# Early expert tiles: first layer computed with the weights stationary and the tile's rows moving

## What was changed

For the two early tiles alone, the new `e_hidden` forms the first layer in transposed shape: a 128 by 128 piece of w1 is the stationary operand, the 128 rows of the tile (xsT) are the moving one, and the result lands in the bank that the transposes used to fill. A half is then 4 pieces of hidden columns, by 4 pieces of the contraction, by 3 part products, each a matmul of 128 moving columns. The relu of h2 and the transposes of h2 go; the relu is taken where the high and the low part are formed (`hidden_relu`, `hidden_rest`). The loop over the later tiles stays as it was, apart from the counts that its waits name. TensorE's code for the early tiles also waits on `early_ok`.

```diff
--- before.py
+++ after.py
@@ -290,6 +290,7 @@
         STATE = (2, 3)
         XS, DOWN = 4, 5
         HT = (2, 3)
+        DIRECT = EARLY
 
         def score_bank(sl, r):
             return 2 * (sl % 2) + r
@@ -658,12 +659,17 @@
                     nc.scalar.copy(y_sb[:, r, :], bank[4 + r][:, :]).then_inc(y_act, 1)
 
             def relu_half(tile):
-                act.wait_ge(e_up[0], tile + 1)
+                act.wait_ge(e_up[0], tile - DIRECT + 1)
                 nc.scalar.activation(h2[:, 0:HALF], bank[0][:, :], ACT.Relu).then_inc(e_relu[0], 1)
 
             def hidden_hi(half, tile):
                 act.wait_ge(e_htr[half], tile + 1)
                 nc.scalar.copy(h2T[:, 0, half * (K2 // 2):(half + 1) * (K2 // 2), :], heads(HT[half])).then_inc(e_hThi[half], 1)
+
+            def hidden_relu(half, tile):
+                act.wait_ge(e_htr[half], tile + 1)
+                nc.scalar.activation(h2T[:, 0, half * (K2 // 2):(half + 1) * (K2 // 2), :], heads(HT[half]),
+                                     ACT.Relu).then_inc(e_hThi[half], 1)
 
             def rows_hi(tile):
                 act.wait_ge(xs_tr, tile + 1)
@@ -679,19 +685,17 @@
                 mlp(blk)
 
             last_T(0)
-            relu_half(0)
             last_T(2)
-            hidden_hi(0, 0)
+            hidden_relu(0, 0)
             split_early(1, PIECES - 1)
             logits_copy(EB, 6)
             rows_hi(1)
-            hidden_hi(1, 0)
+            hidden_relu(1, 0)
             shifted_exp(ET, NT, 2)
             gate_exp(ET, NT, 2)
 
-            relu_half(1)
-            hidden_hi(0, 1)
-            hidden_hi(1, 1)
+            hidden_relu(0, 1)
+            hidden_relu(1, 1)
             rows_hi(EARLY)
             act.wait_ge(tabs_ok, 1)
             nt = act.value_load(ends_i[0:1, E - 1:E], min_val=MINT, max_val=MAXT)
@@ -979,8 +983,14 @@
                 nc.vector.tensor_tensor(h2T[:, 1, ks, :], heads(HT[half]), h2T[:, 0, ks, :].bitcast(F32),
                                         ALU.subtract).then_inc(e_hTlo[half], 1)
 
+            def hidden_rest(half, tile):
+                ks = slice(half * (K2 // 2), (half + 1) * (K2 // 2))
+                dve.wait_ge(e_hThi[half], tile + 1)
+                nc.vector.scalar_tensor_tensor(h2T[:, 1, ks, :], heads(HT[half]), 0.0, h2T[:, 0, ks, :].bitcast(F32),
+                                               ALU.max, ALU.subtract).then_inc(e_hTlo[half], 1)
+
             def relu_half(tile):
-                dve.wait_ge(e_up[1], tile + 1)
+                dve.wait_ge(e_up[1], tile - DIRECT + 1)
                 nc.vector.tensor_scalar(h2[:, HALF:F2], bank[1][:, :], 0.0, None, ALU.max).then_inc(e_relu[1], 1)
 
             def result(buf, tile, scale):
@@ -997,11 +1007,10 @@
 
             for r in (1, 3):
                 last_T(r)
-            hidden_lo(0, 0)
-            relu_half(0)
+            hidden_rest(0, 0)
             split_early(1, PIECES - 1)
             rows_lo(1, XS)
-            hidden_lo(1, 0)
+            hidden_rest(1, 0)
             block_logits(EB, 7)
             dve.wait_ge(rows_out, 16 * NT)
             choose(ET, NT, 2)
@@ -1063,9 +1072,8 @@
             dve.wait_ge(slot_mm, 1)
             link(nc.vector.tensor_reduce(slot_sum[:, :], bank[7][:, 0:2 * NTAB].rearrange("p (c t) -> p t c", c=2), AX.X, ALU.add))
             nc.vector.tensor_scalar(slot_tok[:, :], slot_sum[:, :], float(N), None, ALU.add).then_inc(slots_ok, 1)
-            hidden_lo(0, 1)
-            relu_half(1)
-            hidden_lo(1, 1)
+            hidden_rest(0, 1)
+            hidden_rest(1, 1)
             dve.wait_ge(dve_step, b)
             b = step(nc.vector.tensor_tensor(scale_rest[:, 1, late], scale_rest[:, 0, late], scale_parts[:, 1, late], ALU.subtract))
 
@@ -1340,6 +1348,18 @@
                 if js[-1] == J - 1:
                     ins.then_inc(e_up[half], 1)
 
+            def e_hidden(e, half, chunks):
+                bk = bank[HT[half]]
+                for f in chunks:
+                    col = half * HALF + f * P
+                    for j in range(J):
+                        for a, c in THREE:
+                            ins = nc.tensor.matmul(bk[:, f * P:(f + 1) * P], wexp[:, e, j, c, col:col + P], xsT[:, a, j, :],
+                                                   start=(j == 0 and (a, c) == THREE[0]),
+                                                   stop=(j == J - 1 and (a, c) == THREE[2]))
+                if chunks[-1] == HALF // P - 1:
+                    ins.then_inc(e_htr[half], 1)
+
             def e_downward(wts, kts, tile):
                 for kt in kts:
                     if kt % (K2 // 2) == 0:
@@ -1354,7 +1374,7 @@
                     ins.then_inc(e_down, 1)
 
             def hidden_T(half, tile):
-                pe.wait_ge(e_relu[half], tile + 1)
+                pe.wait_ge(e_relu[half], tile - DIRECT + 1)
                 transposes(HT[half], h2[:, half * HALF:(half + 1) * HALF], e_htr[half])
 
             def last_T(r):
@@ -1370,18 +1390,16 @@
             pe.wait_ge(sq_ok, KT * NB)
             pe.wait_ge(xsTlo_ok, 1)
             pe.wait_ge(elo, early_count(0, J - 1))
-            e_upward(wts, 0, range(J))
+            pe.wait_ge(early_ok, 1)
+            e_hidden(0, 0, range(4))
             for r in (2, 3):
                 last_T(r)
-            e_upward(wts, 1, range(J // 2))
-            hidden_T(0, 0)
-            e_upward(wts, 1, range(J // 2, J))
+            e_hidden(0, 1, range(4))
             tile_logits(EB, 6, yT_last)
             pe.wait_ge(xe_in[1], 16)
             transposes(XS, xs_early[:, 1, :], xs_tr)
             pe.wait_ge(elo, early_count(0, PIECES - 1))
             e_downward(wts, range(1), 0)
-            hidden_T(1, 0)
             pe.wait_ge(logT_ok, NB)
             logits_back(7)
             e_downward(wts, range(1, 6), 0)
@@ -1392,19 +1410,17 @@
             wts = wexp[:, 1:2]
             pe.wait_ge(xsTlo_ok, 2)
             pe.wait_ge(elo, early_count(1, J - 1))
-            e_upward(wts, 0, range(J))
-            e_upward(wts, 1, range(J // 2))
-            hidden_T(0, 1)
+            e_hidden(1, 0, range(4))
+            e_hidden(1, 1, range(2))
             pe.wait_ge(pos_ok, 1)
             for n in range(NT):
                 last = nc.tensor.matmul(bank[7][:, 0:2 * NTAB], in_slot[:, n, :], tok_in[:, n].rearrange("p c t -> p (c t)"),
                                         start=(n == 0), stop=(n == NT - 1))
             last.then_inc(slot_mm, 1)
-            e_upward(wts, 1, range(J // 2, J))
+            e_hidden(1, 1, range(2, 4))
             pe.wait_ge(e_y, 1)
             pe.wait_ge(elo, early_count(1, PIECES - 1))
             e_downward(wts, range(1), 1)
-            hidden_T(1, 1)
             e_downward(wts, range(1, 6), 1)
             pe.wait_ge(xs_in[0], 16)
             transposes(XS, xs[:, 0, :], xs_tr)
```

## What the kernel has to compute

```python
# x: 1536 tokens x 512, the output of a first attention and MLP part
logits = x @ w_gate                       # 8 experts
e_idx = np.argmax(logits, axis=1)
gate_w = softmax(logits)[np.arange(N), e_idx]
eom = 1.0 / (1.0 + np.exp(-(x @ w_output_gate)))
for e in range(8):
    mask = e_idx == e
    h = np.maximum(x[mask] @ w1[e], 0.0)  # w1[e]: 512 x 1024
    ye = h @ w2[e]                        # w2[e]: 1024 x 512
    out[mask] = gate_w[mask, None] * eom[mask, e, None] * ye
```

## Baseline

| | before |
|---|---|
| time, median of 3 runs | 521.9 us (521.26 to 522.23) |
| span of the profiled execution | 520.2 us |
| PE busy | 512.1 us (98%), 2978 instructions |
| PEld busy | 422.7 us (81%) |
| DVE busy | 273.1 us (53%) |
| ACT busy | 202.3 us (39%) |
| PE's share of the chain that ended last | 96% |
| `e_upward` matmuls (L1336) | 94.9 us in 384, mean 395 ns |
| `e_downward` matmuls (L1349) | 97.7 us in 384, mean 401 ns |
| PEclk | 9 (the top digit) in all 40 slices |

### Profiler output for the unedited kernel

The page is one execution under the profiler, slowest core; times in us unless marked ns, Lnnn a source line. Parts: engine busy times, 40 slices in busy tenths (PEclk is TensorE's granted clock), DMA queues, the critical chain, the costliest instruction groups (busy, mean ns, idle before and its releaser), DMA issues.

```text
span 520.2 us, 8865 instructions
## 1 busy us (share of the span) xinstructions
PE 512.1 (98%) x2978; PEld 422.7 (81%) x2979; DVE 273.1 (53%) x452; ACT 202.3 (39%) x329; POOL 70.8 (14%) x80
## 2 busy tenths in 40 slices
PE   8999999999999999999999999999999999999995
PEld 7998888888878888887888887778888888888884
DVE  7886544443422222244556465835665757993222
ACT  4645444333321222244343353127272728762120
POOL 7950000000000000000000200311212122222000
PEclk9999999999999999999999999999999999999999
DMA  8973232222200000271232417243837475951000
GB/s 332 408 262 125 100 108 93 84 79 78 86 1 1 1 0 1 88 277 43 80 121 82 157 66 256 72 157 104 292 120 277 146 256 175 366 198 45 23 20 2
DMA packets 27220, 67.36 MB, mean 130 GB/s; under 512 B 3184, under 2 KB 3312, under 8 KB 27188
## 3 DMA queue, kind: packets, MB, share of 16 engines
q1 hardware_dynamic: 24404, 58.81, 32.2%
q0 software_dynamic: 2640, 7.61, 4.1%
q10 hardware_dynamic: 144, 0.52, 0.2%
HBM read 58.53 MB, written 9.44 MB: 131 GB/s over the span
## 4 chain that ended last, share of the span: by engine, by line
PE 96%; DVE 2%; issue 0%; POOLq 0%; ACT 0%; DVEq 0%
PE bank L1170 25%; PE bank L1260 25%; PE bank L1336 17%; PE bank L1349 16%; PE bank L1142 5%; PE bank L1155 2%; PE bank L1203 2%; PE bank L1194 1%; PE bank L1181 1%; PE bank L1213 1%; PE bank L1283 1%; DVE sc L764 0%; DVE qpow L756 0%; DVE scale_in L1078 0%; POOLq L68 0%
## 5 line engine op out<-in xcount | busy, mean ns | idle before, releaser
L1170 PE MATMUL bank<-x,win 128*128 128x512 f32 x576 | 139.5, 392 | 0.1
L1260 PE MATMUL bank<-wout,hsplit 128*128 128x512 f32 x576 | 137.4, 389 | 0.0
L1170 PEld LDWEIGHTS bank<-x,win 128*128 128x128 f32 x576 | 107.1, 188 | 24.0 <-issue 2.2
L1260 PEld LDWEIGHTS bank<-wout,hsplit 128*128 128x128 f32 x576 | 108.1, 188 | 22.4
L1349 PE MATMUL bank<-wexp,h2T 128*128 (+1 forms) x384 | 97.7, 401 | 0.0
L1336 PE MATMUL bank<-wexp,xsT 128*128 (+1 forms) x384 | 94.9, 395 | 0.1
L1336 PEld LDWEIGHTS bank<-wexp,xsT 128*128 128x128 f32 x384 | 70.6, 188 | 14.4 <-DVE xsT L921 0.5
L1349 PEld LDWEIGHTS bank<-wexp,h2T 128*128 128x128 f32 x384 | 69.5, 188 | 15.0 <-issue 2.4
L936 DVE TENSOR_TENSOR hsplit<-sq_h,hsplit 128x512 fp32r<-128x512 f32 x48 | 33.2, 692 | 78.6 <-ACT hsplit L632 78.4
L931 DVE TENSOR_TENSOR sq_h<-bank,relu_h 128x512 f32<-128x512 f32 x48 | 33.1, 690 | 58.6 <-ACT relu_h L623 58.6
L632 ACT CAST hsplit<-sq_h 128x512 fp32r<-128x512 f32 x48 | 29.8, 621 | 87.6 <-PE bank L1260 81.6
(11 more groups left out here) (182 smaller groups left out, 369.9 us busy)
## 6 DMA issues: line engine op xcount, KB each, us to landing
raw_e<-in_moe_w SPq DMA_DIRECT2D x64, 512.0 KB, 4.9
qk_t<-in_qk_cols SPq DMA_DIRECT2D x11, 512.0 KB, 7.9
kv_n<-in_kv_rows SPq DMA_DIRECT2D x10, 512.0 KB, 6.9
raw_in<-in_moe_w_in SPq DMA_DIRECT2D x16, 256.0 KB, 2.9
raw_out<-in_moe_w_out SPq DMA_DIRECT2D x16, 256.0 KB, 2.6
x_rows<-y_sb SPq DMA_DIRECT2D x12, 256.0 KB, 2.7
x_early<-y_sb SPq DMA_DIRECT2D x8, 256.0 KB, 2.9
qk_t<-in_qk_cols ACTq DMA_DIRECT2D x1, 512.0 KB, 3.5
```

What stands on the lines that cost most here:

```text
L1170: last = nc.tensor.matmul(bank[kt % 2][:, :], win[:, kt, a, j, :], x[:, blk, c, j, :], start=(j == 0 and (a, c) == THREE[0]), stop=(j == J ...
L1260: last = nc.tensor.matmul(bank[4 + r][:, :], hsplit[:, kt % 2, a, r * P:(r + 1) * P], wout[:, kt, c, :], start=(kt == 0 and (a, c) == THRE ...
```

## Measured

Run time went up by 1.6%.

The changed kernel takes 530.12 us (529.55 to 530.41, 4 runs) against 521.76 us (521.26 to 522.23) for the kernel before: 8.36 us more, ratio 1.0158 with a 95% interval of 1.0146 to 1.0171. It is slower by 1.6%, clear of the spread of the runs.

What follows compares the result with a forecast made beforehand. TensorE was taken to bound the kernel where the change acts: 10.9 us added against 6.35 us removed per early tile, 4.6 us more, 9.2 us for two; 521.9 + 9.2 = 531 us, range 528 to 553.

Steps and rivals of the forecast that it cites:

- TensorE bounds this stretch: Between 311 and 331 us matmul groups run with hardly a gap, so TensorE's early-tile first-layer cost reaches the end almost in full.
- The way off TensorE is worth nothing: The shorter way from the bank to h2T on the other engines frees time nobody waits for; no gain counted.
- What was removed: Per early tile, 24 matmuls of 512 columns (5.47 us) and 8 transposes (0.88 us) go from TensorE: 6.35 us.
- What was added: Per early tile, 96 matmuls of 128 columns, each with its own float32r load, at 0.114 us: 10.9 us.
- The two dearer ways: Narrow pieces on TensorE: load plus columns, 0.171 us each (542 us), or lower column rate, 0.228 us (553 us); together 0.35.
- The cheap way: On TensorE loads hide behind columns: 0.057 us a piece, 5.5 us per tile against 6.35, time 520.2 us; faster given 0.03.

## Review

### Why the prediction was right, and where its sizes were off

**What happened.** The change made the kernel slower by 8.36 us (521.76 to 530.12 us, ratio 1.0158, interval 1.0146 to 1.0171). The main cause: in the first layer of the two early expert tiles it turned 48 matmuls of 512 moving columns, 0.228 us each, into 192 of 128 columns, each with a 128x128 float32r weight load of its own. Such a load takes TensorE 0.111 us and sets the spacing, while the 128 columns need only about 0.06 us. The 192 pieces took 21.33 us. What they replaced, those 48 matmuls and 16 transposes, took about 12.7 us. With the weights of each piece cut to 64 columns, which leaves out half of the hidden columns, and as many columns moving as before, a piece fell from 0.111 to 0.060 us and the kernel to 520.45 us. With 192 moving columns in place of 128 a piece stayed at 0.111 us and the kernel at 530.25 us.

**TensorE bounds this stretch: right.** The prediction said that TensorE's cost would pass into the end almost in full, by a chain of waits that it read as far as 331 us. The stage of the early tiles, from their first matmul to the first of the later tiles, grew by 8.18 us (28.46 to 36.64), the 180.5 us behind it did not change, and PE's idle time in the stage was 0.16 us before and none after. What the prediction did not look at is the rest of the stage: from 332.87 to 339.66 us the chain before ran mostly through VectorE and ScalarE, with TensorE busy beside them. With cost added to TensorE this made no difference; with cost taken away it begins to count. When the loads were halved, TensorE came to stand idle for 0.26 us behind the transfer of the next tile's rows.

**The way off TensorE is worth nothing: nearly right.** The relu into h2 (the hidden values before their transposes) and the wait for it were removed, and the prediction gave them no value. In the second early tile the old transposes of h2 had been held up for VectorE's relu; about 0.3 us of that came back: this tile grew by 3.91 us and the first by 4.27 us. VectorE's and ScalarE's busy time in the stage fell by 1.4 and 1.2 us.

**What was removed: right.** Per tile the prediction counted 24 wide matmuls at 0.228 us and 8 transposes at 0.11 us, 6.35 us. In the first tile the groups of the kernel before sum to 2.74 + 1.38 + 1.40 + 0.88 = 6.40 us.

**What was added: right mechanism, size slightly off.** The prediction took 0.114 us per narrow piece, from a range of 0.091 to 0.119 us built on how much longer a float32r load's record is than a bf16 one (188 ns against 97 ns). A piece measured 0.111 us, inside that range. The way of reading it has support: with 64-wide weights a load's record was 57 ns shorter (192 to 135 ns) and a piece 51 ns. The pick of 0.114 within the range is another matter: it leaned on the transposes' 0.110 us, whose loads have records of 140 ns and not 188, and no reason ties the two. That it came within 3% is in part luck. The stated low end of 528 us does not follow from the range either, as 0.091 us a piece would be about 526.7 us. Over 192 pieces 0.111 in place of 0.114 us is 0.6 us less, and with the 0.3 us above it explains most of the step from the 9.2 us predicted to the 8.2 us by which the stage grew. In the Trainium skill, "TensorE: Matmul & The Clock Gate", section "LDWEIGHTS (loading the stationary operand)", a load is put at its columns divided by 1.2, in ns. For 128 columns that would be an estimate of 107 ns; the trace's 111 ns agrees within 4%.

**The two dearer ways: both refuted.** The prediction gave 0.35 to the load and the columns adding up (542 us) or a narrow piece running at a lower rate per column (553 us). Pieces of 64, 128 and 192 moving columns at full clock took 0.112, 0.111 and 0.111 us. Under a sum or a lower rate they would have differed.

**The cheap way: refuted too.** It had the loads hide behind the columns, for 520.2 us. A piece took 0.111 us and not 0.057 us, because 128 columns take only about half a load's time. The run with 64-wide weights, 520.45 us, comes near what that case would have been worth. It is not that case itself, as it leaves out half of the hidden columns.

**It is the number of pieces, not where they stand.** With the change made for the first early tile alone, the kernel took 526.29 us, 4.4 us more than the kernel before, about half of the whole.

### What to carry to other kernels

In these runs the price of a float32r matmul with a fresh weight load on TensorE was the longer of its load and its moving columns. A 128-wide float32r load took 0.111 us, and 192 columns still hid under it, while 512 columns took 0.228 us and hid the load in turn. So before swapping operands to save a transpose, count loads and not only columns: per tile the eight transposes saved 0.88 us, and 96 narrow pieces in place of 24 wide matmuls cost 5.2 us more. By these figures, putting the 128-row operand on the moving side could pay where more than one tile can move past the same weights; that was not run.

### What the runs showed that was not expected

With only 64 moving columns per piece the granted TensorE clock fell to 0.50 (its 1.2 GHz level, from 2.4 GHz), though PE and PEld were recorded as busy without a gap: 1.00 from 341 to 345 us, 0.57 in the next microsecond, 0.50 from 346 to 350 us. It was back at 1.00 by 341 us, and after the second fall by 375 us, with wide matmuls running in between. At half clock a piece took 0.213 us (25 in 5.33 us) against 0.112 us at full (37 in 4.13 us), so the load's time went with the clock. The kernel took 548.03 us, 17.9 us more than with 128 columns, for less arithmetic. This was one run, but the clock fell twice in it, each time within such a row of pieces. With 128 or 192 moving columns, or with 64-wide weights, it did not fall (mean clock 0.999, 1.000 and 0.999). What in the pieces makes the difference was not tried. A busy PE in the profile is therefore no warrant of a full clock.
